# One program in place of three blocks, the ahead-loaded rows turned after the last attention tile, and q, k and logits of a tile in one padded transfer

## The diff under test

The three blocks become one: each stage's per-engine functions are called one after the other in a single block, and semaphores take the place of the barriers. TensorE reads the flag before the last attention tile's row matmul. The turn of the ahead-loaded rows moves from the step of tile 23's scores to behind the last tile's read; the second-layer weights ahead are all loaded after these rows, and the high and low splits of the first-layer weights are spread anew. Host code places neutral rows (0, 0 and 40) between the halves, so a tile's q, k and logits come in one transfer of 112 partitions from tile 3 on. In the first expert tile two pieces of VectorE work (`rows_of_tiles`, `gates_of_tokens`) come earlier.

```diff
@@ attention
-        KEPT_BY = {... 10: 18, 11: 18, 12: 19, 13: 19, 14: 20, 15: 20, 18: 22, 19: 22}
+        KEPT_BY = {... 10: 17, 11: 18, 12: 18, 13: 19, 14: 19, 15: 19}
...
-                for par in range(2):
-                    sp.dma_start(qkf_in[par * PAD:par * PAD + D, b].rearrange("p a j t -> p (a j t)"),
-                                 qkf[n, par]).then_inc(qkf_landed[b], 16)
+                sp.dma_start(qkf_in[0:ROWS, b].rearrange("p a j t -> p (a j t)"), qkf[n]).then_inc(qkf_landed[b], 16)
...
-            sp.wait_ge(y_done, NT - 3)
-            first.load_w2(sp, e, w2, ahead_sems, range(0, 2))
             for b in range(B):
                 sp.wait_ge(scattered[b], 16 * (LATE // B))
             sp.wait_ge(scattered_late, 16 * B)
             first.load_rows(sp, e, x_regions, ahead_sems)
-            first.load_w2(sp, e, w2, ahead_sems, range(2, GR))
+            first.load_w2(sp, e, w2, ahead_sems)
...
@@ scalar
-                if at(c, CH) and b == 0:
-                    first.hi_w1(nc, act, 2, ahead_sems)
-                    first.hi_x(nc, act, xT_ps, ahead_sems)
                 if at(c, CH) and b == 1:
                     kept(tile(c, b, 2))
-                    first.hi_w1(nc, act, 3, ahead_sems)
+                    first.hi_x(nc, act, xT_ps, ahead_sems)
...
+                if at(c, CH - 1) and b == B - 1:
+                    first.hi_w1(nc, act, 0, ahead_sems)
+                if at(c, CH) and b == 0:
+                    first.hi_w1(nc, act, 1, ahead_sems)
+                    first.hi_w1(nc, act, 2, ahead_sems)
+                if at(c, CH) and b == 1:
+                    first.hi_w1(nc, act, 3, ahead_sems)
@@ tensor
-                if at(c, CH) and b == 0:
-                    pe.wait_ge(ks_done, GROWN)
-                    first.turn(nc, pe, xT_ps, ident, ahead_sems)
                 if at(c, CH) and b == 1:
                     read(c, b, tile(c, b, 2))
                     ...
+                    pe.wait_ge(ks_done, GROWN)
+                    first.turn(nc, pe, xT_ps, ident, ahead_sems)
                 if t := tile(c, b, 3):
+                    if n == NT - 1:
+                        shared.needed = shared.flag_of(pe, flag)
                     pe.wait_ge(yT_kept, n + 1)
@@ general_attention, on each engine
-        block = ctx.enter_context(nc.Block(no_gpsimd_drain=True))
-            return eng.If(eng.value_load(flag[0:1, 0:1], min_val=0, max_val=1) > 0)
+        def if_needed(eng, needed=None):
+            return eng.If((shared.flag_of(eng, flag) if needed is None else needed) > 0)
@@ experts
+        hv_ps = ps("h_ps", [P, 2, TB])
         xT2_ps = ps("xT2_ps", [P, 2, TB])
-        hv_ps = ps("h_ps", [P, 2, TB])
-        block = ctx.enter_context(nc.Block(no_gpsimd_drain=True))
...
+            sp.wait_ge(shared.x_kept, NT)
+            sp.wait_ge(shared.ended, 16 * B)
...
+            dve.wait_ge(shared.x_kept, NT)
             rt.choose(nc, dve, CH - 1, B, marks, 0)
@@ vector, first expert tile
                     lo_w2(0, 3)
+                    rows_of_tiles()
                     next_w1(0)
...
                 lo_h(3)
                 if place == "first":
+                    gates_of_tokens()
                     next_w1(1)
                     next_w1(2)
...
-                if place == "first":
-                    rows_of_tiles()
-                    gates_of_tokens()
@@ build
+        block = ctx.enter_context(nc.Block(no_gpsimd_drain=True))
+        @block.tensor
+        def _(pe):
+            own.tensor(pe)
+            general.tensor(pe)
+            rest.tensor(pe)
...
@@ host
+        pads = np.broadcast_to(np.array([0.0, 0.0, 40.0], a.dtype)[:, None, None], (NT, PAD - D, 3, PR, P))
+        return np.concatenate([a[:, 0], pads, a[:, 1]], axis=1).reshape(NT, ROWS, 3 * PR * P)
```

More of the change, by code:

```diff
@@ L150, in scatter, with __init__, sem, flag_of @@
             in_=self.x[:, n % SLOTS, :], in_offset=None)
+class Programs:
+    def __init__(self, sync, gpsimd, scalar, vector, tensor):
+        self.sync, self.gpsimd, self.scalar, self.vector, self.tensor = sync, gpsimd, scalar, vector, tensor
+class Handover:
+    FLAG_KNOWN = 4
+    def __init__(self, nc, ctx):
+        def sem(name):
+            return ctx.enter_context(nc.semaphore(name))
+        self.own_steps = sem("own_steps")
+        self.x_kept = sem("x_kept")
+        self.ended = sem("ended")
+        self.left = sem("left")
+        self.w1_split = sem("w1_split")
+        self.x_split = sem("xm_split")
+        self.ahead = Ahead.Sems(nc, ctx, "")
+    def flag_of(self, eng, flag):
+        eng.wait_ge(self.own_steps, self.FLAG_KNOWN)
+        return eng.value_load(flag[0:1, 0:1], min_val=0, max_val=1)
 class Ahead:
@@ L225, in load_w1, with load_w2 @@
             sp.dma_start(self.w1_in[:, g], w1[e][:, g * KD * G1:(g + 1) * KD * G1]).then_inc(s.w1_landed, 16)
-    def load_w2(self, sp, e, w2, s, parts=range(GR)):
-        for g in parts:
+    def load_w2(self, sp, e, w2, s):
+        for g in range(GR):
             sp.dma_start(self.w2_raw[:, g], w2[e][:, g * 2 * DM:(g + 1) * 2 * DM]).then_inc(s.w2_landed, 16)
@@ L256, in lo_x, with attention @@
         dve.wait_ge(s.x_hi, 1)
-        nc.vector.tensor_tensor(self.x_lo[:], xT, self.x_hi[:].bitcast(F32), ALU.subtract)
-def attention(nc, qkf, v, w_gate, modality, bias, ident, rt, first, w1, w2, decay, flag, x_regions):
+        return nc.vector.tensor_tensor(self.x_lo[:], xT, self.x_hi[:].bitcast(F32), ALU.subtract)
+def attention(nc, shared, qkf, v, w_gate, modality, bias, ident, rt, first, w1, w2, decay, flag, x_regions):
     with ExitStack() as ctx:
@@ L412, in first_load @@
                 eng.wait_ge(pads_set[b], 1)
-                eng.dma_start(qkf_in[rows, b, 2].rearrange("p j t -> p (j t)"), qkf[b, par, :, f_cols:]).then_inc(f_landed[b], 16)
+                eng.dma_start(qkf_in[rows, b, 2].rearrange("p j t -> p (j t)"), qkf[b, rows, f_cols:]).then_inc(f_landed[b], 16)
             else:
@@ L483, in _, with gpsimd @@
             first.load_rows(sp, e, x_regions, ahead_sems)
-            first.load_w2(sp, e, w2, ahead_sems, range(2, GR))
-        @block.gpsimd
-        def _(pool):
+            first.load_w2(sp, e, w2, ahead_sems)
+        def gpsimd(pool):
             def token_bias():
@@ L556, in _, with scalar @@
             pool.wait_ge(ended, 16 * B)
-        @block.scalar
-        def _(act):
+        def scalar(act):
             def neg_logs(c, b, n):
@@ L581, in step @@
                     nc.scalar.activation(rise[:, s % 2], run[:, s % 2, :, 1:P + 1], ACT.Exp).then_inc(factors, 1)
+                if at(c, 0) and b == 1:
+                    keys_kept(tile(c, b, 1))
                 if (t := tile(c, b, -1)) and not (at(c, 0) and b == 0):
                     neg_logs(*t)
[L584 to L588, removed]
+                if (t := tile(c, b, 1)) and t[2] < GROWN and not (at(c, 0) and b == 1):
+                    keys_kept(t)
                 if (t := tile(c, b, 3)) and t[2] < GROWN:
@@ L618, in step, with keys_kept @@
                     kept(t)
[L619 to L622, removed]
+                if at(c, CH - 1) and b == B - 1:
[5 more added lines that the diff above has]
+                    first.hi_w1(nc, act, 3, ahead_sems)
+            def keys_kept(t):
+                _, s, n = t
+                act.wait_ge(k_turned, n + 1)
+                wait_past(act, ds_done, n - 3)
+                nc.scalar.copy(ks[:, s], ks_ps[:, :, 0:ROWS]).then_inc(ks_done, 1)
             def kept(t):
@@ L636, in _, with vector @@
             steps(step)
-        @block.vector
-        def _(dve):
+        def vector(dve):
             set_pads(nc.vector, 0)
@@ L672, in step @@
                     if at(t[0], 0) and s < FIRST_TWO:
-                        dve.wait_ge(qkf_landed[s], 32)
+                        dve.wait_ge(qkf_landed[s], FIRST_LOADS[s])
                     nc.vector.tensor_tensor(kT[:, s], qkf_in[:, s, 1], rise[:, s % 2], ALU.mult)
                     nc.vector.tensor_tensor(qT[:, s], qkf_in[:, s, 0], fall[:, s % 2], ALU.mult).then_inc(scaled, 1)
+                if at(c, 0) and b == 1:
+                    clamp(*tile(c, b, -1))
+                    hold(c, b)
                 if (t := tile(c, b, -1)) and not (at(c, 0) and b == 0):
                     sums(*t)
-                if at(c, 0) and b == 1:
-                    hold(c, b)
                 if (t := tile(c, b, 2)) and t[2] < GROWN:
@@ L689, in step @@
                 if at(c, CH) and b == 1:
-                    first.lo_w1(nc, dve, 2, ahead_sems)
                     dve.wait_ge(flag_sum, 1)
                     nc.vector.tensor_scalar(least[:], flag_ps, 0.5, None, ALU.is_gt).then_inc(own_steps, 1)
-                    dve.wait_ge(own_steps, 2)
-                    nc.vector.tensor_copy(flag[:], least[:])
+                    dve.wait_ge(own_steps, 3)
+                    nc.vector.tensor_copy(flag[:], least[:]).then_inc(own_steps, 1)
```

(82 more changed lines are left out.)

50 lines of the change are left out of this document (28 added, 22 removed).

## The computation

```python
def _attn_ref(q, k, v, f_logit):                # (4, 8, 768, 48)
    f = 1.0 / (1.0 + np.exp(-f_logit))
    for t in range(S):
        state = f[:, :, t, :, None] * state + np.einsum('bhd,bhe->bhde', k[:, :, t], v[:, :, t])
        y[:, :, t] = np.einsum('bhd,bhde->bhe', q[:, :, t], state)
...
def _moe_ref(x, modality_id, w_gate, modality_bias, w1, w2):
    logits = x @ w_gate + modality_bias[modality_id]
    e_idx = np.argmax(logits, axis=1)
...
        h = np.maximum(x[mask] @ w1[e], 0.0)
        out[mask] = gate_w[mask, None] * (h @ w2[e])
...
def _moe2_ref(x, w_gate, w_val, w_out, rms_g):
    rms = np.sqrt(np.mean(x * x, axis=-1, keepdims=True) + 1e-06)
    xn = x / rms * rms_g
    g = xn @ w_gate
    silu = g * (1.0 / (1.0 + np.exp(-g)))
    val = xn @ w_val
    return (silu * val @ w_out).astype(np.float32)
```

## Baseline

| | before |
|---|---|
| median of three runs | 852.22 us |
| the profiled execution | 848.39 us, span in the trace 846.6 us |
| TensorE (PE) busy | 815.0 us, 96% |
| VectorE (DVE) busy | 452.4 us, 53% |
| ScalarE (ACT) busy | 379.8 us, 45% |
| GpSimd (POOL) busy | 138.3 us, 16% |
| mean granted clock | 0.988 |
| last attention instruction to first expert matmul | 140.85 us to 143.49 us |

### Its profile

How to read it: one execution, slowest core, us unless ns; L and a number is a source line. 1 busy time by engine, 2 the same in 40 slices (tenths; PEclk the granted TensorE clock), 3 DMA queues, 4 the chain that set the end, 5 groups by cost and what they waited for, 6 DMA issues and landing times.

```text
span 846.6 us, 15716 instructions
## 1 busy us (share of the span) xinstructions
PE 815.0 (96%) x5624; PEld 740.5 (87%) x5624; DVE 452.4 (53%) x715; ACT 379.8 (45%) x742; POOL 138.3 (16%) x170
## 2 busy tenths in 40 slices
PE   6999987989999999989999999999999999999997
PEld 6888866989999999988889888888888888888887
DVE  7989894868776666644444343343333334333332
ACT  5999973746665555544223312232232233223222
POOL 4003042178660000010001100100020010001001
PEclk9999996999999999999999999999999999999999
DMA  9988874879878987622001000200100000000000
GB/s 184 201 161 210 178 232 145 289 272 353 290 226 254 317 297 245 217 58 94 0 1 57 19 2 1 74 0 0 37 37 0 0 37 0 0 0 37 0 0 37
DMA packets 44121, 96.59 MB, mean 114 GB/s; under 512 B 9200, under 2 KB 25072, under 8 KB 43952
## 3 DMA queue, kind: packets, MB, share of 16 engines
q1 hardware_dynamic: 39984, 85.81, 34.7%
q0 software_dynamic: 3840, 9.47, 3.1%
q10 hardware_dynamic: 256, 0.79, 0.4%
HBM read 76.75 MB, written 19.29 MB: 113 GB/s over the span
## 4 chain that ended last, share of the span: by engine, by line
PE 79%; issue 1%; DMA 1%; DVE 1%; POOL 0%; SPq 0%; ACT 0%; DVEq 0%; ACTq 0%
PE h_ps L1852 16%; PE h_ps L1853 16%; PE h_ps L1851 16%; PE ym_ps L1851 7%; PE ym_ps L1853 7%; PE ym_ps L1852 7%; PE xTm_ps L1851 3%; PE xTm_ps L1853 3%; PE xTm_ps L1852 3%; PE xT_ps L1868 1%; PE xTm_ps L1859 1%; DMA w_raw<-in_w 1%; POOL out L1533 0%; DMA x_regions<-zero_row 0%; DVE w_lo L1729 0%
## 5 line engine op out<-in xcount | busy, mean ns | idle before, releaser
L1826 DVE TENSOR_TENSOR gs<-h_ps,sig 128x512 f32<-128x512 f32 x72 | 49.8, 692 | 176.5 <-ACT sig L1640 176.5
L1640 ACT ACTIVATE sig<-h_ps 128x512 f32<-128x512 f32 x72 | 43.1, 598 | 159.7 <-PE h_ps L1853 159.7
L1651 ACT CAST h_hi<-hid 128x512 fp32r<-128x512 f32 x72 | 44.6, 620 | 150.2 <-DVE hid L1829 150.2
L1851 PE MATMUL h_ps<-x_hi,w_hi 128*128 128x256 f32 x312 | 89.7, 288 | 6.6 <-DVEq L1753 3.4
L1852 PE MATMUL h_ps<-x_hi,w_lo 128*128 128x256 f32 x312 | 89.3, 286 | 0.0
L1853 PE MATMUL h_ps<-x_lo,w_hi 128*128 128x256 f32 x312 | 89.3, 286 | 0.0
L1853 PE MATMUL h_ps<-w_lo,wg_hi 128*128 128x512 f32 x216 | 85.2, 394 | 0.0
L1852 PE MATMUL h_ps<-w_hi,wg_lo 128*128 128x512 f32 x216 | 85.0, 394 | 0.0
L1851 PE MATMUL h_ps<-w_hi,wg_hi 128*128 128x512 f32 x216 | 84.1, 389 | 0.0
L1853 PE MATMUL h_ps<-w_lo,wv_hi 128*128 128x512 f32 x216 | 84.1, 389 | 0.0
L1851 PE MATMUL h_ps<-w_hi,wv_hi 128*128 128x512 f32 x216 | 84.0, 389 | 0.0
(11 more groups left out here) (237 smaller groups left out, 1794.2 us busy)
## 6 DMA issues: line engine op xcount, KB each, us to landing
w_raw<-in_w SPq DMA_DIRECT2D x52, 384.0 KB, 5.1
w_in<-in_w SPq DMA_DIRECT2D x52, 384.0 KB, 5.4
qkf_in<-in_qkf SPq DMA_DIRECT2D x43, 288.0 KB, 5.0
y_sorted<-x_tiles SPq DMA_DIRECT2D x13, 384.0 KB, 3.3
v_in<-in_v SPq DMA_DIRECT2D x24, 192.0 KB, 5.3
x_regions<-zero_row SPq DMA_DIRECT2D x12, 384.0 KB, 3.1
x_tiles<-x_regions SPq DMA_DIRECT2D x12, 384.0 KB, 3.8
g_in<-in_wg SPq DMA_DIRECT2D x3, 768.0 KB, 7.2
```

The source lines that it names most:

```text
L1640: nc.scalar.activation(sig[:], g_ps, ACT.Sigmoid).then_inc(sig_done, 1)
L1651: nc.scalar.copy(h2_hi[:, fb % HELD], hid[:]).then_inc(h2_hi_done, 1)
L1826: nc.vector.tensor_tensor(gs[:], g_ps, sig[:], ALU.mult).then_inc(gs_done, 1)
L1851: nc.tensor.matmul(out, hi, rhs_hi, start=first, stop=False)
```

## Timing with the edit

| | before | after |
|---|---|---|
| median | 852.17 us (4 runs, 850.54 to 854.04) | 840.13 us (4 runs, 838.38 to 842.06) |
| profiled execution, and its span | 848.39, 846.6 us | 838.90, 837.2 us |
| PE busy | 815.0 us (96%) | 815.4 us (97%) |
| DVE, ACT busy | 452.4, 379.8 us | 452.2, 379.7 us |
| mean granted clock | 0.988 | 0.988 |

A forecast was written before the change was run, and what follows sets the result against it. The prediction took the kernel after 150 us to be bound by TensorE and summed 852.2 - 2.5 (turn) - 2 (handover) - 1.5 (clock) = 846.2 us, with a range of 840.5 to 851.5 us.

The forecast's parts named there:

- Direction, and that the time carries through: Whole kernel: time won ahead of the first expert matmul carries to the end; faster by over 0.3%, chance 0.82.
- The turn: Transposing the ahead-loaded rows near the end of attention: done later, TensorE no longer stands 2.96 us waiting; 2.5 us won.
- The handover: Last attention matmul to first expert matmul, TensorE idle 3.38 us: barriers go, flag read moves earlier, jump remains; 2 us won.
- The clock: At 145 to 150 us, granted clock 0.52: with less idle time before, some speed comes back; 1.5 us won.
- The larger transfer: Attention loop: a tile's transfer grows from 96 to 112 partitions, DMA share already 1.02; counted as nothing.
- the slower case: Full queues at 206 GB/s stretch, last 20 tiles wait some 0.6 us each: 12 us lost, 858 us; slower, chance 0.08.
- The moved VectorE pieces: First expert tile: VectorE work placed earlier, counted as zero.

## Afterwards

### Why the prediction was right and wrong

The main cause, the largest single part of the 12.0 us, is the new order of work at the end of attention: with the turn early (the transposing of the rows loaded ahead, which TensorE has to wait for), half of the second-layer weights loaded ahead of these rows, the old places of the weight splits and the old counts of the scatters put back together, the kernel took 845.3 us against 840.1 us. It was 7.1 us ahead of the kernel before, measured beside it, instead of 12.0: 5.0 us of the gain. With the three blocks and their barriers added the lead was 4.9 us (2.2 us less), and with the two VectorE pieces back at the end of the first expert tile too it was 2.3 us (2.6 us less), which is left to the start and the transfers. Before rounding this adds up to the 12.0 us. The last two figures (2.6 and 2.3 us) come from runs measured together. The first two (5.0 and 2.2 us) come from runs measured apart, each against its own kernel before, and are less sure: by the plain medians, 840.1, 845.3 and 846.2 us, they are 5.1 and 0.9 us, with 1.1 us left over.

- **Direction, and that the time carries through: right.** Time won ahead of the first expert matmul was to stay, because the rest is bound by TensorE. The lead was 11.6 us at the fourth expert tile and still 11.6 us at the last. The profiled execution then lost 2.1 us of it to a low clock in its last expert tile.
- **The turn, 2.5 us: right mechanism, too small.** The prediction counted the 2.96 us wait for the rows and nothing around it. That wait went as forecast: the late turn has none. The whole order at the end is worth 5.0 us in the time, and the lead grew by 5.9 us from tile 22 to the last attention matmul. Three things were left out. The first weight split stood on ScalarE ahead of tile 23's factors and waited 1.76 us for its load; the idle time of TensorE ahead of tile 23's scores fell from 1.89 to 0.69 us, and putting the splits back alone made tile 23's product start 1.1 us later. The weights loaded ahead of the rows held the rows back: with both that order and the early turn back, the rows were issued at 126.4 us instead of 122.6 us, TensorE idled 6.08 us ahead of the turn, and the kernel took 844.6 us. And the wait went together with a low clock: 0.50 from 126 to 135 us before, 0.88 after.
- **The handover, 2 us: about right.** The idle time fell from 3.38 to 1.88 us, 1.5 us. In the time the barriers are worth 0.9 to 2.2 us beside the old end, by the way it is counted, and nothing measurable alone (839.4 us). Without them TensorE waits for the weight splits instead, or, where those are ready, for the routing of the last rows: with the early turn it went on at once but stopped 2.25 us inside the first expert tile for VectorE's counts.
- **The clock, 1.5 us at 145 to 150 us: about the right size, wrong place.** The first expert matmuls are as slow as before, 0.41 us each, from 135.0 to 141.7 us instead of from 143.5 to 149.6 us. What the clock gave, it gave earlier, at the end of attention. Estimated from the busy time and the granted clock between 120 and 156 us, the low clock costs at most 6.7 us before and 5.1 us after, 1.6 us less, while idle time falls by 5.6 us. The nearness to 1.5 us is luck. No run kept the clock up with the waits in place.
- **The larger transfer, 0: right.** TensorE's pace in the loop is the same: from tile 4 to tile 22 it takes 90.2 us before and after. The fear behind the slower case, full queues stretched by a sixth more bytes, was wrong: the DMA share from 20 to 40 us fell from 1.02 to 0.91 while the rate rose from 206 to 233 GB/s.
- **The moved VectorE pieces, 0: wrong.** They were not off the path: ten small instructions stood between the second tile's high and low split while TensorE idled 3.47 us. Their old place costs 2.6 us, with a wait of 4.39 us instead of 0.75 us.
- **The start was not in the sum at all.** Clamping tile 2's logits waited 1.45 us for their load ahead of tile 1's products. The prediction read that wait as a reason why transfers do not matter, and missed that the diff moves the clamp behind the products: 1.6 us, which stay to the end of the loop.

The step that failed is the two terms put at nothing. The prediction set the moved pieces of VectorE work at zero without looking at what they stood in front of, and left the start out. With the start, the transfers and the pieces new and everything else old, the kernel took 846.2 us against 851.1 us for the kernel before beside it: 4.9 us where the sum had 0. The rest, the end of attention, the handover and the clock, gave 7.1 us where it had 6.0, too little because the turn was priced by its own wait alone. So the sum came to 6.0 us instead of 12.0 us, and its range ended at 840.5 us, just above the measured 840.1 us.

### What to carry to other kernels

Parts of a change can stand in for each other: rows that come late do no harm if their use is last (issued at 125.85 us in the run with two transfers per tile, they still cost no wait ahead of the turn), and an early use costs less if the rows are early (a wait of 1.72 us against 6.08 us). Putting one part back then shows nothing in the median, and only putting them back together shows the 5 us. Compare each run with the kernel before measured beside it: that median moved by 1.3 us from one set of runs to another, which is as much as some parts are worth. When an instruction is moved in an engine's program, look at what it used to stand in front of, small ones too: ten instructions of 0.15 to 0.34 us were worth 2.6 us. And compare traces at an event far enough behind the change: with the splits put back, 3.1 us at the first expert matmul had shrunk to 0.7 us by the fourth expert tile.

### What the runs showed of the hardware

The granted clock after an idle time of the same length is not always the same. Ahead of the last expert tile's matmuls TensorE idles 2.63 us after the change and 2.62 us before it. After the change the clock then fell, in windows of 5 us:

```profile
355.00:360.00 5.00, 2.52 (x12) 2.53 (x13) 0.96 (x1) 2.49 (x7) 0.00 (x0) 0.69 0.21 79
360.00:365.00 5.00, 5.00 (x29) 5.00 (x29) 0.69 (x1) 1.87 (x6) 1.66 (x4) 0.63 0.00 0
```

Before the change it stayed:

```profile
366.00:371.00 5.00, 2.38 (x19) 2.07 (x18) 1.18 (x2) 2.05 (x5) 0.00 (x0) 1.00 0.26 97
371.00:376.00 5.00, 4.63 (x33) 4.46 (x33) 2.39 (x6) 2.71 (x8) 1.67 (x4) 1.00 0.00 0
```

This is where the 2.1 us of lead went between 361 and 391 us. All eleven traces, each of another variant of the kernel, have this idle time, 2.61 to 2.64 us long; in six of them the clock fell within 10 us behind it, in five it stayed at 1.00. It may be one reason why executions of one kernel lie 1.3 to 7.6 us apart; no two traces of one kernel are there to show it. The Trainium skill, "TensorE: Matmul & The Clock Gate", Part 1, says that the number of slow matmuls at the start of a kernel differs from run to run with the gate's phase; the traces here show such differences in the middle of a kernel too.

Loads issued just ahead of scatters go together with a later completion of the scatters: with two weight parts of 384 KB issued at 117.76 us, the rows that wait for the last scatter were issued 5.7 us behind its end instead of 2.0 us, and the DMA share from 120 to 122 us was 1.02 instead of 0.51. Over all traces this delay is 3.5 to 5.7 us in the five with the weights ahead of the rows and 1.9 to 3.2 us in the six without.
